# A fused attention and two-layer MoE kernel: seven block products instead of eight in the gated stage

**Profile.** One profiled execution on the slowest core, in us unless ns is written; L12 is line 12 of the kernel. 1 busy time (PEld: TensorE's weight loads), 2 busy tenths in 40 slices (PEclk: granted clock), 3 DMA queues, 4 the chain that ended last, 5 costly groups with the idle time before them and its releaser, 6 DMA issues.

```text
span 1464.7 us, 30147 instructions
## 1 busy us (share of the span) xinstructions
PE 1453.2 (99%) x7954; PEld 1259.6 (86%) x7955; DVE 960.9 (66%) x1957; ACT 705.6 (48%) x1583; POOL 509.7 (35%) x653
## 2 busy tenths in 40 slices
PE   9999999999999999999999999999999999999998
PEld 7899999999988888888888888888888878888887
DVE  5688888888845563737465563734777777776552
ACT  5677887888842112221212121224566656665541
POOL 5676767667830020211202020220233233333332
PEclk9999999999999999999999999999999999999999
DMA  7354343443530012030202012044676777775432
GB/s 256 123 134 111 102 114 98 110 103 99 156 126 16 29 58 72 14 86 0 86 0 86 29 57 72 15 92 135 195 245 230 234 243 226 234 234 169 152 126 74
DMA packets 111243, 173.51 MB, mean 118 GB/s; under 512 B 52976, under 2 KB 72176, under 8 KB 106978
## 3 DMA queue, kind: packets, MB, share of 16 engines
q1 hardware_dynamic: 103618, 152.82, 34.8%
q0 software_dynamic: 7584, 20.17, 4.3%
HBM read 123.66 MB, written 50.34 MB: 119 GB/s over the span
## 4 chain that ended last, share of the span: by engine, by line
PE 96%; DVE 2%; DMA 1%; ACT 1%; issue 1%; POOL 0%; SPq 0%; DVEq 0%; ACTq 0%; POOLq 0%
PE bank L170 85%; PE bank L720 8%; PE bank L732 2%; DMA arena<-w 1%; DVE absmax L638 0%; DVE xs L615 0%; DMA arena<-w3T 0%; DVE arena L650 0%; PE bank L1775 0%; DVE big L322 0%; PE bank L1886 0%; ACT xs L555 0%; PE bank L1783 0%; PE bank L1794 0%; ACT big L832 0%
## 5 line engine op out<-in xcount | busy, mean ns | idle before, releaser
L170 PE MATMUL bank<-big,xs 128*128 (+1 forms) x2100 | 481.3, 390 | 3.8 <-issue 1.4
L170 PEld LDWEIGHTS bank<-big,xs 128*128 128x128 f32 x2100 | 392.9, 188 | 88.0 <-issue 5.0
L170 PE MATMUL bank<-xs,big 128*128 128x512 f32 x1728 | 396.1, 390 | 0.0
L170 PEld LDWEIGHTS bank<-xs,big 128*128 128x128 f32 x1728 | 323.5, 188 | 66.9
L170 PE MATMUL bank<-big 128*128 128x512 f32 (+1 forms) x1632 | 324.3, 347 | 0.0
L170 PEld LDWEIGHTS bank<-big 128*128 128x128 f32 (+1 forms) x1632 | 254.8, 164 | 33.8
L1523 DVE TENSOR_TENSOR arena<-arena,bank 128x512 f32<-128x512 f32 x72 | 49.4, 686 | 229.7 <-PE bank L170 229.7
L1098 POOL TENSOR_TENSOR arena<-arena 128x512 f32<-128x512 f32 x32 | 39.1, 1233 | 430.9 <-DMA arena<-rec_scratch 430.9
L1254 ACT COPY arena<-bank 128x512 f32<-128x512 f32 x72 | 42.4, 589 | 296.6 <-PE bank L170 296.6
L1448 DVE CUSTOM_DVE_ANT_0 arena<-arena 128x512 f32<-128x512 f32 x256 | 159.4, 689 | 19.8 <-ACT arena L1274 19.8
L720 PE MATMUL bank<-arena 128*128 128x66 f32 (+1 forms) x1152 | 147.7, 269 | 0.0
(11 more groups left out here) (195 smaller groups left out, 1426.1 us busy)
## 6 DMA issues: line engine op xcount, KB each, us to landing
arena<-we SPq DMA_DIRECT2D x32, 1024.0 KB, 5.7
h_scratch<-arena SPq DMA_DIRECT2D x37, 512.0 KB, 5.4
arena<-h_scratch SPq DMA_DIRECT2D x148, 128.0 KB
kqraw<-kq SPq DMA_DIRECT2D x32, 576.0 KB, 3.8
rows_scratch<-arena SPq DMA_DIRECT2D x36, 256.5 KB, 4.5
xT_scratch<-arena SPq DMA_DIRECT2D x32, 288.0 KB
arena<-v SPq DMA_DIRECT2D x64, 128.0 KB, 2.4
arena<-xT_scratch SPq DMA_DIRECT2D x8, 1024.0 KB, 5.5
```

The source lines that it names most:

```text
L170: ins = nc.tensor.matmul(out, left[a], right[b], start=first and n == 0, stop=last and n == 2)
```

**Starting point.**

| | value |
|---|---|
| time, median of 3 runs | 1466.84 us (1466.4 to 1467.64) |
| span of the profiled execution | 1464.7 us |
| TensorE busy | 1453.2 us (99%) |
| TensorE weight loads busy | 1259.6 us (86%) |
| VectorE busy | 960.9 us (66%) |
| ScalarE busy | 705.6 us (48%) |
| GpSimd busy | 509.7 us (35%) |
| chain that ended last, share on TensorE | 96% |
| granted TensorE clock | full in all 40 slices |
| DMA, mean over the span | 118 GB/s |

**Computes.**

```python
# attention with random features: q, k, v are [8, 8, 576, 64], w_phi is [64, 128]
def phi(x):
    proj = einsum('bhsd,df->bhsf', x, w_phi)
    proj = proj - max(abs(proj), axis=-1, keepdims=True)
    return concatenate([exp(proj), exp(-proj)], axis=-1)
q_p, k_p = phi(q), phi(k)
x = (q_p @ (k_p^T @ v)) / (q_p @ sum_s(k_p) + 1e-6)      # as rows: [4608, 512]

# gated stage
a, b = x @ w1, x @ w2                                     # [512, 1024] each
x2 = (a * b) @ w3 @ w_out                                 # [1024, 1024], [1024, 512]

# experts: each row goes to one of 8
logits = x2 @ w_gate
e, g = argmax(logits), max(softmax(logits))
out = g * (relu(x2 @ w1_e[e]) @ w2_e[e])                  # [512, 1024], [1024, 512]
```

**Modification.** The first product of the gated stage is written as a product of 2 x 2 blocks. For step j the left side has the two halves of the depth (256 each) of 128 columns of w1 (first row) and of w2 (second row); the right side has the same halves of the depth of x for the two halves of the block's tokens (256 each). Seven products of sums of blocks give the four results, by Winograd's form of Strassen's scheme. Each is 6 matmuls of 256 tokens (two chunks, three passes). The sums of PSUM results are formed partly by adding further products into a bank that has been copied out, and partly on VectorE. The seven combinations of the weights are made during the attention stage, one step's set with each batch, stored to DRAM in high and low parts, and loaded into five slots in SBUF as the steps go (two steps' sets stay). GpSimd makes the combinations and the low parts of x, ScalarE the high parts. The product with w34 is spread over the steps, two behind, and accumulates in four banks. The logits of the block before are taken in portions between the steps. Buffers, the start of the experts' weights and the last block's routing are moved to suit. A line of @@ in the diff only names the place.

```diff
+HT = BT // 2
+XP = 2 * HT
+NP = 7
+NX = NP * XP
+SLOT = NP * 2 * P
+LAG = 2
+RING_AT = dict(w34=4 * CW, ab=6 * CW, ke=6 * CW, split=6 * CW + 3 * BT, evict=6 * CW + 3 * BT + SLOT)
+A11, A12, A22, S3, S1, S2, S4 = range(NP)
+B11, T1, T2, B21, B22, T3, T4 = range(NP)
+PRODUCT_OF = (1, 5, 6, 2, 3, 7, 4)
+FACTORS = {1: (A11, B11), 2: (A12, B21), 3: (S4, B22), 4: (A22, T4), 5: (S1, T1), 6: (S2, T2), 7: (S3, T3)}
+SLOT_OF = (1, 0, 2, 4, 1, 3, 2, 4)
+SLOT_AT = (0, SLOT, 2 * SLOT, 3 * SLOT, RING_AT["split"])
+RESIDENT = (1, 5)
+LOGITS_AT = (2, 2, 7, 7, 7, 7, 0, 0)
...
+    m["wsets"] = nc.dram_tensor("w_scratch", [FC, P, 2 * SLOT], F32).ap()
...
-def gated_products(nc, pe, m, i, j, ready):
-
-    w12 = m["w12"].rearrange("p s (w c f) -> p s w c f", w=2, c=DC)
-    xs = m["xs"][:].rearrange("p s (c n) -> p s c n", c=DC)
-    for w in range(2):
-        for c in range(DC):
-            if w == 0:
-                ready(c)
-            last = split3(nc, m["bank"][2 * w + j % 2][:], parts(w12[:, :, w, c, j * P:(j + 1) * P]),
-                          parts(xs[:, :, c]), c == 0, c == DC - 1)
-        last.then_inc(m["ab_mm"], 1)
+def slot_use(i, j):
+
+    at = [q for q in range(FC) if SLOT_OF[q] == SLOT_OF[j]]
+    return at.index(j) + 1 + len(at) * i if j not in RESIDENT else 1
+
+def load_slot(sp, m, j):
+
+    sp.dma_start(m["slots_f"][SLOT_OF[j]], m["wsets"][j].rearrange("p (s n) -> p s n", s=2)
+                 ).then_inc(m["w_slot"][SLOT_OF[j]], 16)
+
+def product(nc, pe, m, i, j, n, ps, first):
+
+    w, x = FACTORS[n]
+    if j == 0:
+        pe.wait_ge(m["x_lo"], NP * i + x + 1)
+    ws = m["slots"][SLOT_OF[j]].rearrange("p s (n k f) -> p s n k f", n=NP, k=2)
+    xs = m["xs"][:].rearrange("p s (n k t) -> p s n k t", n=NP, k=2)
+    for k in range(2):
+        ins = split3(nc, ps[:, 0:HT], parts(ws[:, :, w, k]), parts(xs[:, :, x, k]),
+                     first and k == 0, k == 1, skip_group_check=not first)
+    ins.then_inc(m["p_mm"][n - 1], 1)
+
+def a_bank(m, j):
+
+    return m["bank"][j % 2]
+
+def c_bank(m, i, j):
+
+    return m["bank"][3 if isinstance(i, int) and i == 0 and j == 0 else 7]
+
+def products_p1_p5(nc, pe, m, i, j):
+
+    pe.wait_ge(m["w_slot"][SLOT_OF[j]], 16 * slot_use(i, j))
+    if not (isinstance(i, int) and i == 0 and j < 2):
+        pe.wait_ge(m["ab_f"], FC * i + j - 1)
+    product(nc, pe, m, i, j, 1, a_bank(m, j), True)
+    if not (isinstance(i, int) and i == 0 and j == 0):
+        pe.wait_ge(m["sums_done"], 3 * (FC * i + j) - 1)
+    product(nc, pe, m, i, j, 5, m["bank"][2], True)
+
+def product_p4(nc, pe, m, i, j):
+
+    pe.wait_ge(m["sums_done"], 3 * (FC * i + j) + 3)
+    if j == 0:
+        pe.wait_ge(m["x_lo"], NP * i + NP)
+    product(nc, pe, m, i, j, 4, a_bank(m, j), False)
+
+def product_p6(nc, pe, m, i, j):
+
+    pe.wait_ge(m["parts_out"], 3 * (FC * i + j) + 1)
+    product(nc, pe, m, i, j, 6, a_bank(m, j), False)
+
+def product_p2(nc, pe, m, i, j):
+
+    if not (isinstance(i, int) and i == 0 and j == 0):
+        pe.wait_ge(m["sums_done"], 3 * (FC * i + j) - 2)
+    product(nc, pe, m, i, j, 2, c_bank(m, i, j), True)
+
+def products_p3_p7(nc, pe, m, i, j):
+
+    pe.wait_ge(m["parts_out"], 3 * (FC * i + j) + 2)
+    product(nc, pe, m, i, j, 3, m["bank"][2], False)
+    pe.wait_ge(m["parts_out"], 3 * (FC * i + j) + 3)
+    product(nc, pe, m, i, j, 7, a_bank(m, j), False)
+
+def evict_p1_p5(act, m, i, j):
+
+    act.wait_ge(m["p_mm"][0], FC * i + j + 1)
+    act.copy(m["evict"][j % 2][:, 0], a_bank(m, j)[:, 0:HT]).then_inc(m["parts_out"], 1)
+    act.wait_ge(m["p_mm"][4], FC * i + j + 1)
+    act.copy(m["evict"][j % 2][:, 2], m["bank"][2][:, 0:HT]).then_inc(m["parts_out"], 1)
+
+def evict_u2(act, m, i, j):
+
+    act.wait_ge(m["p_mm"][5], FC * i + j + 1)
+    act.copy(m["evict"][j % 2][:, 1], a_bank(m, j)[:, 0:HT]).then_inc(m["parts_out"], 1)
+
+def sum_c11(dve, m, i, j):
+
+    dve.wait_ge(m["parts_out"], 3 * (FC * i + j) + 1)
+    dve.wait_ge(m["p_mm"][1], FC * i + j + 1)
+    p1 = m["evict"][j % 2][:, 0]
+    dve.tensor_tensor(p1, p1, c_bank(m, i, j)[:, 0:HT], ALU.add).then_inc(m["sums_done"], 1)
+
+def sums_c12_c22(dve, m, i, j):
+
+    dve.wait_ge(m["parts_out"], 3 * (FC * i + j) + 3)
+    dve.wait_ge(m["p_mm"][2], FC * i + j + 1)
+    u2, p5 = m["evict"][j % 2][:, 1], m["evict"][j % 2][:, 2]
+    dve.tensor_tensor(u2, u2, m["bank"][2][:, 0:HT], ALU.add).then_inc(m["sums_done"], 1)
+    dve.wait_ge(m["parts_out"], 3 * (FC * i + j) + 2)
+    dve.wait_ge(m["p_mm"][6], FC * i + j + 1)
+    dve.tensor_tensor(p5, p5, a_bank(m, j)[:, 0:HT], ALU.add).then_inc(m["sums_done"], 1)
+
...
+def combine_t3(pool, m, x):
+
+    pool.tensor_tensor(x[T3], x[B22], x[T1], ALU.subtract).then_inc(m["comb"], 1)
+
+def combine_t1_t2_t4(pool, m, x, i):
+
+    pool.wait_ge(m["comb"], 4 * i + 1)
+    pool.tensor_tensor(x[T1], x[T1], x[B11], ALU.subtract).then_inc(m["comb"], 1)
+    pool.wait_ge(m["comb"], 4 * i + 2)
+    pool.tensor_tensor(x[T2], x[B22], x[T1], ALU.subtract).then_inc(m["comb"], 1)
+    pool.wait_ge(m["comb"], 4 * i + 3)
+    pool.tensor_tensor(x[T4], x[B21], x[T2], ALU.subtract).then_inc(m["comb"], 1)
+
+def x_high(act, m, x, n):
+
+    act.copy(x_views(m["xs"][:, 0])[1][n], x[n]).then_inc(m["x_hi"], 1)
+
+def x_low(pool, m, x, i, n):
+
+    pool.wait_ge(m["x_hi"], NP * i + n + 1)
+    pool.tensor_tensor(x_views(m["xs"][:, 1])[1][n], x[n], x_views(m["xs"][:, 0])[1][n].bitcast(F32),
+                       ALU.subtract).then_inc(m["x_lo"], 1)
 
 
...
@@ attention stage: one eighth of the weight combinations with each batch @@
+                if c == 0:
+                    sp.wait_ge(wc_lo, 2 * b + 2)
+                    sp.dma_start(m["wsets"][ds(b, 1)].rearrange("a p (s n) -> p (a s) n", s=2), m["slots_f"][SLOT_OF[3]]
+                                 ).then_inc(wc_out, 16)
+                    if not at_end(b):
+                        load_wraw(b + 1)
...
+            def weight_sums(n):
+
+                dve.wait_ge(wc_in, 16 * n + 16)
+                dve.tensor_tensor(wsum[:, 0], wraw[:, 3], wraw[:, 2], ALU.add).then_inc(wc_sum, 1)
+                dve.tensor_tensor(wraw[:, 3], wraw[:, 0], wraw[:, 3], ALU.subtract).then_inc(wc_sum, 1)
+                dve.wait_ge(wc_sum, 4 * n + 2)
+                dve.tensor_tensor(wsum[:, 1], wsum[:, 0], wraw[:, 0], ALU.subtract).then_inc(wc_sum, 1)
+                dve.wait_ge(wc_sum, 4 * n + 3)
+                dve.tensor_tensor(wsum[:, 2], wraw[:, 1], wsum[:, 1], ALU.subtract).then_inc(wc_sum, 1)
 
...
@@ gated stage, SyncE: streaming the slots @@
+            def slot_after(i, j, used):
+
+                sp.wait_ge(p_mm[3], FC * i + used + 1)
+                load_slot(sp, m, j)
 
...
+                slot_after(i, 4, 0)
+                slot_after(i, 6, 2)
+                slot_after(i, 7, 3)
+                if more:
+                    slot_after(i, 0, 4)
...
+                if has_before(i):
+                    store_block(i - 1)
+                if more:
+                    slot_after(i, 2, 6)
+                if has_before(i):
+                    rows_landed(i - 1)
+                if more:
+                    slot_after(i, 3, 7)
...
@@ GpSimd @@
+            def x_prepared(i):
+                pool.wait_ge(x_in, 64 * i)
                 for c in range(DC):
                     pool.wait_ge(r_in[c % 2], 64 * i + 32 * (c // 2) - 32)
-                    pool.tensor_tensor(xin[:, c], xin[:, c], rin[:, c % 2], ALU.mult).then_inc(x_norm, 1)
+                    pool.tensor_tensor(raw[c], raw[c], rin[:, c % 2].rearrange("p (t n) -> p t n", t=2), ALU.mult
+                                       ).then_inc(x_norm, 1)
+                pool.wait_ge(x_norm, DC * i + DC)
+                combine_t3(pool, m, xst)
+                combine_t1_t2_t4(pool, m, xst, i)
+                for n in range(NP):
+                    x_low(pool, m, xst, i, n)
...
@@ VectorE @@
+            def product_t1(i, j):
+                dve.wait_ge(m["sums_done"], 3 * (FC * i + j) + 1)
+                dve.wait_ge(p_mm[3], FC * i + j + 1)
+                dve.tensor_tensor(abf[:, j % 2, 0:HT], m["evict"][j % 2][:, 0], a_bank(m, j)[:, 0:HT], ALU.mult
+                                  ).then_inc(ab_f, 1)
+
+            def product_t2(i, j):
+                if not has_before(i) and j == 0:
+                    dve.wait_ge(m["num_done"], 4 * PAIRS)
+                dve.wait_ge(m["sums_done"], 3 * (FC * i + j) + 2)
+                dve.wait_ge(m["sums_done"], 3 * (FC * i + j) + 3)
+                dve.tensor_tensor(abf[:, j % 2, HT:BT], m["evict"][j % 2][:, 1], m["evict"][j % 2][:, 2], ALU.mult)
 
...
+                    if j >= 1:
+                        product_t1(i, j - 1)
+                    if has_before(i) or j > 0:
+                        sum_c11(dve, m, i, j)
+                    if j >= 1:
+                        low(i, j - 1)
+                    if j == 6 and has_before(i):
                         gates(i - 1)
```

(98 more changed lines are left out.)

487 lines of the change are left out of this document (269 added, 218 removed).

**Predicted.** The prediction took TensorE to bound the gated stage: 1466.8 us before, less 29 us of matmul time, plus 6 us for added work and waits, gives 1444 us, range 1431 to 1464, with a chance of 0.82 for faster.

**Effect.** The edit cost 8.5% of the run time.

| | before | after |
|---|---|---|
| time, median of 4 runs | 1467.03 us (1466.4 to 1467.64) | 1590.67 us (1583.62 to 1599.0) |
| span of the profiled execution | 1464.7 us | 1581.8 us |
| start of the span to the first gated product | 412.1 us | 464.1 us |
| from there to the experts' first product | 599.7 us | 649.6 us |
| the rest | 452.9 us | 468.1 us |

After to before is 1.0846, with a 95% interval of 1.0822 to 1.087: the kernel became 8.5% slower. All three stages lost time: 52, 50 and 15 us, together the 117.1 us between the two spans. The profiled execution of the kernel after is the fastest of its four, so its stages add up to some 7 us less than the 124 us between the medians.

What follows compares the result with a forecast made beforehand.

Steps and rivals of the forecast that it cites:

- the saving of 29 us: Gated stage, TensorE: 42 matmuls at 0.120 us make a period 5.04 us, 0.40 us less; 72 periods save 29 us.
- the price of this added work: Whole kernel: work added to other engines and the waits it brings take 6 us in all off the gain.
- Weight sums and first waits cost perhaps 2 us: Attention stage: weight sums there and first waits at its end were to cost perhaps 2 us.
- The slots land in time: Gated stage: weight streaming, 11 MB a block in about 62 us (177 GB/s), was expected to land in time.
- close but inside: Gated stage, VectorE: 7.0 us of work in a 7.7 us period, with up to 0.5 us of waiting a block.
- The strongest way to the other side: Gated stage: handoffs or late slots cost 0.5 us in each of 72 periods, 36 us, about 1474 us; slower had 0.14.

**Why the prediction was wrong.**

The forecast was 1444 us, 23 us less than before; 1590.67 us was measured, 124 us more. The main cause is that the saving of 29 us is matmul time, and everything that pays for it was put on engines, a queue and an order of work on which TensorE then waits: in the profiled executions its idle time rose from 11.5 to 116.8 us. The step that failed is the price of this added work: the forecast took off 6 us for it, and with the saving it cost 117.1 + 29.5 = 147 us.

TensorE's idle time rose by 105.3 us (38.6 in the attention stage, 59.8 in the gated stage, 6.9 in the rest), its busy time by 11.8 us although 29.5 us of matmuls had gone; together this is the 117.1 us between the two spans. Of the 41 us by which it was busy longer than its matmuls would take, about 28 us are the slower clock (item 6).

1. **The saving: right.** The forecast took 42 matmuls of 256 columns at 120 ns in place of 24 of 512 at 227 ns, 0.40 us a step. Undisturbed steps take 5.03 against 5.44 us, 29.5 us over 72 steps.

2. **"Weight sums and first waits cost perhaps 2 us": the term most wrong.** The attention stage became 52 us longer. With seven of the eight sets of weight combinations not made, 44 of them were gone (first gated product at 420.3 instead of 464.1 us; before, 412.1). The forecast gave these 2 us without a sum, and the stage had little room: up to its end VectorE, ScalarE and GpSimd were busy for 334, 315 and 281 of 412 us before, and TensorE was idle for 4.3 us. After, VectorE and GpSimd were busy there for 30 and 29 us more, and TensorE was idle for 42.9 us. About 13 us was order: with the sums asked for earlier, TensorE's waits for ScalarE, which had stood for them, fell from 15.8 to 3.7 us. The rest is amount: with everything in this stage reordered the first gated product still came at 450.0 us; without the stores at 448.5, and without GpSimd's low parts too at 440.4.

3. **"The slots land in time": wrong, by order, not by rate.** The slots are the places in SBUF for the streamed weights. The forecast argued from a mean of 177 GB/s for them; the stage moved 200 GB/s in all, and yet seven loads of weights came late, 32.5 us of waits. The load for the fifth of a block's eight steps (step 4) stood in SyncE's queue behind loads that waited for GpSimd, which waited 10 us for its scatter of token numbers. Issued ahead of them, it cut these waits to 5.4 us.

4. **VectorE "close but inside" its period: wrong.** The forecast priced a logit at its distance of 0.61 us in the kernel before and added up 7.0 of 7.7 us. Beside GpSimd's operations on SBUF the same instruction takes 1.77 instead of 0.69 us, and the change gives GpSimd four more combinations and more low parts in these very steps: a burst of seven logits took 8.65 us in a period of 7.78. At first this was hidden behind the late weights: with their load issued earlier, 30.2 us of waits for VectorE came up and the kernel gained only 6.7 us. The two limits lay side by side, and removing one paid little. With both eased (loads earlier, at most six logits in a burst but in the last block, GpSimd's wait for its scatter later) and the routing of item 5 earlier, the gated stage took 615.2 us instead of 649.6.

5. **Not counted: the last block's routing.** The change takes the logits in later portions, so its choices come later, and nothing is left to cover the gather of the experts' first rows: TensorE waited 16.9 us for it, then 6.4 us for the next. One step earlier the first wait was 5.9 us and the kernel 13.5 us faster. Before, the gather started at 988.13 us and TensorE first needed its rows at 1000.85 us; after, at 1105.46 and 1109.01 us.

6. **Not counted: the clock.** Behind a wait of 11.5 us the next 42 matmuls took 7.62 instead of 5.03 us. The mean granted clock fell from 0.999 to 0.971. TensorE was busy for 56.9 us at the lower of the clock's two levels, half the full one, so that this cost about 28 us (an estimate, half of it). By stage, busy time less what the matmuls would take is 13.4 + 19.5 + 8.3 = 41 us (the middle one is 589.75 - (599.70 - 29.5)). The 13 us that the clock leaves weren't tested. Most may be how busy time is counted: every pause ends the overlap of one matmul with the next (0.39 us long at a distance of 0.227), and the table of TensorE's waits has 59 pauses instead of 9, which gives some 8 us. Of the last stage's 8.3 us some 3.5 us aren't loss at all: 36 small matmuls of the router and its transposes, which stood in the middle stage before, have moved into it. So a forecast must add to waits of this kind about a quarter for the clock (28 to 105).

The strongest way to the other side was named as handoffs or late slots at 0.5 us in each of 72 periods, 1474 us. Its kind was right, its form and size were not: the waits are few and long, and over a third of the added idle time lay outside the 72 periods, in the stage where the sets are made. Against the forecast that stage is off by 50 us through one term, and the gated stage, 49.9 us longer instead of 29.5 us shorter, by 79 us through several (items 3 to 6).

Better order brings back 63 of the 124 us: with the sums, stores, loads, routing and copies reordered and four combinations of x moved from GpSimd to VectorE the kernel takes 1527.86 us, 4.1% slower than before. In it the middle stage still takes 612.0 against 599.7 us, and of the 3.1 us that a block should gain, 0.3 are left on average. Not even leaving out seven of the eight sets' making gets below the kernel before: that version took 1512.98 us. What stays open: how the last 20 us of the attention stage divide between the raw weights' loads, VectorE's sums and ScalarE's high parts; 12 us of short pauses in TensorE's sequence there that the trace assigns to nothing; and what brought 13.8 us when two small matmuls of the routing moved behind the step's second product, since the two profiled executions took the same time.

**What to carry to other kernels.**

When TensorE is 99% busy, a scheme that trades matmuls for additions pays only if the additions fit beside *every* stage that they are put in: sum each engine's period where the new work lands, at the durations that instructions have beside the other engines' new work, and give a stage with no margin a price instead of zero. Read the order in which one queue issues its loads before arguing with a mean rate, and follow what each of them waits for. Count a wait of TensorE with the slow matmuls behind it (a quarter more in this kernel), and expect that the removal of one wait first shows the next.

**What the runs showed of the hardware.**

- A logit (VectorE, two inputs in SBUF, 128 x 512) takes 0.69 us alone and 1.77 us beside a GpSimd operation on SBUF of about 1.6 us; the operation of 128 x 256 with one input in PSUM stays at 0.41 us.
- After 11.5 us of idle time TensorE ran the next 42 short matmuls in 7.62 instead of 5.03 us, in a window of 8 us with a mean granted clock of 0.63; from 518 to 548 us it was 1.00. Over the whole kernel after, TensorE was busy for 56.9 us at the lower level, before for none.
- Short matmuls, each with its own weight load, took 120 ns for 256 columns in the undisturbed steps, against 227 ns for 512: two in place of one cost 13 ns more.
- The four runs of the kernel after spread by 1% (1583.62 to 1599.0 us), those of the kernel before by 0.1%; the versions between lie from 0.15% (weights loaded earlier, 1582.22 to 1584.56) to 1.1% (1533.33 to 1549.64). Why is open. A profile of one execution can so differ from the median by more than an edit is worth.
